# Value pieces of an attention pair spread over eight tile steps, with the splits for the next pair placed in steps 0 to 6

**Profiler page.** The page is one execution under the profiler, slowest core; times in us unless marked ns, Lnnn a source line. Parts: engine busy times, 40 slices in busy tenths (PEclk is TensorE's granted clock), DMA queues, the critical chain, the costliest instruction groups (busy, mean ns, idle before and its releaser), DMA issues. The chain is left out here.

```text
span 1288.8 us, 20531 instructions
## 1 busy us (share of the span) xinstructions
PE 1197.1 (93%) x6960; PEld 1015.2 (79%) x6960; DVE 478.6 (37%) x1005; ACT 499.1 (39%) x941; POOL 466.2 (36%) x538
## 2 busy tenths in 40 slices
PE   5998989989889979999999999999947999999999
PEld 4565555655549869898999989898947999999998
DVE  6666666666643653121211212121216221312311
ACT  4555555556547114333333333333324222222221
POOL 4555555555503015454645545454534000000000
PEclk9999999989999988999999999999987999999999
DMA  5323223232224063433342423433315012011000
GB/s 153 112 71 124 91 79 123 95 102 88 66 75 116 28 238 144 155 103 125 114 138 82 130 93 119 163 112 114 107 55 206 17 58 73 8 65 65 8 25 25
DMA packets 59346, 124.56 MB, mean 97 GB/s; under 512 B 10096, under 2 KB 18288, under 8 KB 59312
## 3 DMA queue, kind: packets, MB, share of 16 engines
q1 hardware_dynamic: 52512, 101.83, 23.3%
q0 software_dynamic: 6800, 22.29, 5.3%
HBM read 102.08 MB, written 22.02 MB: 96 GB/s over the span
## 5 line engine op out<-in xcount | busy, mean ns | idle before, releaser
L1039 POOL TENSOR_TENSOR e_w_lo<-k_w_raw,e_w_hi 128x512 fp32r<-128x512 f32 (+1 forms) x97 | 160.6, 1672 | 76.3 <-ACT e_w_hi L1110 75.4
L1091 PE MATMUL ps<-e_xT_hi,e_w_hi 128*128 128x320 f32 x512 | 158.9, 310 | 0.2 <-issue 0.2
L1091 PE MATMUL ps<-e_xT_lo,e_w_hi 128*128 128x320 f32 x512 | 158.8, 310 | 0.0
L1091 PE MATMUL ps<-e_xT_hi,e_w_lo 128*128 128x320 f32 x512 | 158.7, 310 | 0.0
L499 DVE TENSOR_REDUCE neg_max<-ps 128x1 f32<-128x576 f32 x144 | 109.0, 757 | 124.0 <-PE ps L326 115.9
L1164 DVE SCALAR_TENSOR_TENSOR e_hT_lo<-ps,e_hT_hi 128x320 fp32r<-128x320 f32 x128 | 63.0, 492 | 199.2 <-ACT e_hT_hi L1131 199.2
L1306 PE MATMUL ps<-g_xT_hi,g_w_hi 128*128 128x384 f32 x384 | 129.8, 338 | 3.2 <-DVE g_g_sb L1409 1.8
L1306 PE MATMUL ps<-g_xT_hi,g_w_lo 128*128 128x384 f32 x384 | 129.5, 337 | 0.0
L1306 PE MATMUL ps<-g_xT_lo,g_w_hi 128*128 128x384 f32 x384 | 129.4, 337 | 0.0
L1103 PE MATMUL ps<-e_w_hi,e_hT_hi 128*128 128x512 f32 x320 | 128.2, 401 | 0.0
L1103 PE MATMUL ps<-e_w_hi,e_hT_lo 128*128 128x512 f32 x320 | 125.0, 391 | 0.0
(11 more groups left out here) (201 smaller groups left out, 2345.0 us busy)
## 6 DMA issues: line engine op xcount, KB each, us to landing
k_w_raw<-in_moe_w SPq DMA_DIRECT2D x18, 2048.0 KB, 8.4
a_q_raw<-in_q SPq DMA_DIRECT2D x15, 640.0 KB, 4.4
a_k_raw<-in_k SPq DMA_DIRECT2D x15, 576.0 KB, 5.6
g_y_rows<-y_scratch SPq DMA_DIRECT2D x10, 768.0 KB, 6.1
v_sb<-in_v SPq DMA_DIRECT2D x16, 352.0 KB, 2.9
k_raw<-x_scratch SPq DMA_DIRECT2D x18, 256.0 KB, 2.7
out<-g_o_sb SPq DMA_DIRECT2D x18, 256.0 KB, 2.0
x_scratch<-e_x_rows SPq DMA_DIRECT2D x16, 256.0 KB, 2.3
```

What stands on the lines that cost most here:

```text
L1039: nc.gpsimd.tensor_tensor(lo[:, c, :], raw[:, c, :], as_f32(hi[:, c, :]), ALU.subtract).then_inc(lo_sem, 1)
L1091: last = nc.tensor.matmul(ps[:, 2 * (f % 2) + half, 0:HALF], w[:, c, f * P:(f + 1) * P], x[:, c, cols], start=(c == 0 and r == 0), stop=(c ...
```

**Timings so far.**

- time, median of 3 runs: 1288.47 us (1287.28 to 1289.15)
- profiled execution, its own time: 1290.57 us
- span of its profile: 1288.8 us
- granted TensorE clock, mean: 0.966
- TensorE busy (PE): 1197.1 us (93%)
- VectorE (DVE): 478.6 us (37%)
- ScalarE (ACT): 499.1 us (39%)
- Pool: 466.2 us (36%)

**Reference program.**

```python
scores = scale * np.matmul(q, k.transpose(0, 1, 3, 2))      # 4 batches x 8 heads, 576 x 576, head size 64
thresh = np.max(scores, axis=-1, keepdims=True) - tau
scores = np.where(scores >= thresh, scores, -1000000000.0)
scores = scores - np.max(scores, axis=-1, keepdims=True)
attn = np.exp(scores)
attn = attn / (np.sum(attn, axis=-1, keepdims=True) + 1e-09)
x = np.matmul(attn, v)                                       # the change acts up to here
...
# then: a mixture of 8 experts (top 2), and a gated layer (a * b) @ w3 @ w_out
```

**Patch.** TensorE: pieces 0 and 1 of a pair's own values move to its steps 7 and 8, the other eight to steps 0 to 4 of the next pair; in each step the order is transposes, scores, values; the output's transposes come in steps 5 and 6. ScalarE copies the output ahead of the step's other copies. VectorE computes the reciprocals in step 3 and normalises in steps 6 and 7, ahead of the mask of the step. Pool's ten splits stand in steps 0 to 6, two each in steps 0, 2 and 3.

```diff
@@ Pool
+            SPLITS = ((0, 1), (2,), (3, 4), (5, 6), (7,), (8,), (9,), (), ())
...
-                        for n in ((0, 1) if t == 0 else (t + 1,)):
+                        for n in SPLITS[t]:
                             split(g + 1, 1 - par, n)
@@ TensorE
-            VALUES = (((0, 0), (0, 1)), ((0, 2), (0, 3)), ((0, 4),), ((1, 0), (1, 1)), ((1, 2), (1, 3)), ((1, 4),))
+            OWN = {7: ((0, 0),), 8: ((0, 1),)}
+            LATE = {0: ((0, 2),), 1: ((0, 3), (0, 4)), 2: ((1, 0),), 3: ((1, 1), (1, 2)), 4: ((1, 3), (1, 4))}
...
+                before = not (first and par == 0)
                 for t in range(TPP):
-                    before = not (first and par == 0)
                     if t > 0:
                         transposes(g, par, t - 1)
                     elif before:
                         transposes(g - 1, 1 - par, PACK)
-                    pieces = VALUES[t] if before and t < len(VALUES) else ()
-                    for x in pieces[:1]:
-                        values(g - 1, late, 1 - par, *x, first=first)
                     if not (last and par == 1 and t + 2 >= TPP):
                         scores(step_of(g, t, 2)[0], parity(par, t, 2), (t + 2) % TPP, first and t + 2 < TPP)
-                    for x in pieces[1:]:
-                        values(g - 1, late, 1 - par, *x, first=first)
-                    if before and t == 6:
-                        out_main(g - 1)
-                    if before and t == 7:
-                        out_tail(g - 1)
+                    for x in OWN.get(t, ()):
+                        values(g, it, par, *x, first=not before)
+                    if before:
+                        for x in LATE.get(t, ()):
+                            values(g - 1, late, 1 - par, *x)
+                        if t == 5:
+                            out_main(g - 1)
+                        if t == 6:
+                            out_tail(g - 1)
...
-            for pieces in VALUES:
+            for pieces in LATE.values():
                 for x in pieces:
                     values(g, ITS - 1, 1, *x)
@@ ScalarE
+                    if before and t in (2, 5):
+                        o_copy(g - 1, t // 3, first and par == 1)
                     if t > 0:
                         copies(g, par, t - 1, first)
                     elif before:
                         copies(g - 1, 1 - par, PACK)
                     if not (last and par == 1 and t + 1 >= TPP):
                         exponent(step_of(g, t, 1)[0], parity(par, t, 1), (t + 1) % TPP)
-                    if before and t in (2, 5):
-                        o_copy(g - 1, t // 3, first and par == 1)
@@ VectorE
                         maximum(*step_of(g, t, 1))
+                    if not (first and par == 0):
+                        if t == 3:
+                            reciprocals(g - 1, 1 - par)
+                        if t == 6:
+                            norm_main(late, 1 - par, first)
+                        if t == 7:
+                            norm_tail(g - 1, 1 - par)
                     mask(g, par, t, first)
-                    if not (first and par == 0):
-                        if t == 5:
-                            reciprocals(g - 1, 1 - par)
-                        if t == 7:
-                            norm_main(late, 1 - par, first)
-                        if t == 8:
-                            norm_tail(g - 1, 1 - par)
```

**Forecast.** TensorE was taken to pace attention except in each pair's last steps. Saving 2.52 us less net costs gave about 2.2 us a pair, 33 us over 15 pairs, plus 1 us drain: 1288.5 - 34 = 1254, range 1243 to 1267.

**After the run.** Faster: a run takes 4.9% less time than it did.

The changed kernel took 1224.97 us (1223.58 to 1226.55), against 1288.81 us of the kernel before in the same comparison: a ratio of 0.951 with a 95% interval of 0.949 to 0.952. The profiled execution took 1225.5 us, its profile spans 1223.7 us, 65.1 us less than the one before. As the diff has it, the ten value pieces of a pair stand in seven steps, its own 7 and 8 and then 0 to 4 of the next pair, not in eight as the title says.

What follows compares the result with a forecast made beforehand.

Steps and rivals of the forecast that it cites:

- the order of the products: Attention steps: tail waits cost 0.7 to 0.9 us a pair, normalisation 0.1 to 0.2; fewer switches return 0.5 to 0.7.
- the price of a pair: One attention pair, read from one timeline stretch, takes 232.21 - 210.32 = 21.89 us.
- The two waits that vanish: TensorE's attention waits for k_lo and for the normalisation go: 1.78 + 0.74 = 2.52 us a pair saved.
- The tail waits: Scores behind transposes wait for ScalarE's tail copy, 0.23 us each; three or four more cost 0.7 to 0.9 us a pair.
- Fewer switches: TensorE in attention changes less often between values and other products, returning 0.5 to 0.7 us a pair.
- The normalisation ahead of the mask: VectorE's normalisation (0.68 us), placed before the mask, may show for 0.1 to 0.2 us a pair.
- The rival: In attention, five tail waits of 0.23 us and a 0.68 us norm cost 3 us a pair: 1296 us, chance 0.04.

**Why it was faster by nearly twice what was predicted.**

The prediction was 1254 us (1243 to 1267), a gain of 34 us; the kernel took 1224.97 us, a gain of 63.8 us, and lies 18 us under the range. The direction and the main mechanism, the two waits that go, were right. Of the 29 us between forecast and time, about 16 are a term that the sum did not have, the lower clock, and about 14 are a term with the wrong sign, the order of the products.

**The main cause.** TensorE waited in every pair of heads but the last for Pool to finish the last split of the next pair's keys (`k_lo`), up to 1.79 us at a time when it had nothing else to do. With only Pool's splits placed earlier, and all else as before, the kernel took 1248.9 us: 39.7 of the 64 us come from that. Splits back in their old steps in the otherwise changed kernel cost 34.2 us. The wait itself, 1.6 to 1.8 us in each of 15 pairs, makes 26 us, and the lower clock that followed it 16.7 us (below); together that is 3 us more than the 39.7 us.

**The step that failed: the price of a pair.** The prediction took 21.89 us as the time of a pair, from one stretch of the timeline, counted what idle time would go, and left TensorE's busy time at what it was but for fewer switches. That stretch was one of the four short periods among fourteen; the ten others took 23.3 to 23.5 us. In those the clock granted to TensorE fell to the 1.2 GHz level (a mean of 0.52 between 193.2 and 196.7 us) soon after it had idled for `k_lo`, and four value products took 1.23 us instead of 0.71. This term of 1.56 us in ten periods, 16 us, is missing from the sum. It is shown, not only argued: with the wait kept and its idle time filled with twelve useless products the kernel ran in 1271.9 us, 16.7 us faster than before, at granted clock 1.00 in attention and with every period at 21.8 to 21.9 us. The wait is not the whole condition for a dip: in the otherwise changed kernel with Pool's splits in their old steps it lasted 1.90 us, and in the profiled execution the clock fell in only two of fourteen periods. What decides there stays open. The Trainium skill's page "TensorE: Matmul & The Clock Gate", section "HAM oscillation — how this bites in real kernels", describes a kernel in which every wait outlasts the burst of products before it, and the clock is down again for every burst. The traces agree that the clock falls again and again with waits between products, and that it stays up without them: its mean between 100 and 300 us was 0.94 before and is 1.00 after. They differ in the size of the wait: here it was 1.78 us in a period in which TensorE was busy for 20.90 of 23.46 us, and the clock fell all the same, in ten periods of fourteen.

**The two waits that vanish.** Put at 1.78 us for `k_lo` and 0.74 us for the normalisation of the output, 2.52 us a pair together, and kept in full. This was right, or nearly: both are gone from all fourteen periods, and with Pool's splits alone moved the periods are 20.2 us, 1.7 us under the short ones of before. The value pieces that were to fill steps 7 and 8 do so: TensorE is busy for 18.59 of 18.67 us.

**The tail waits: present, but free.** The prediction charged 0.7 to 0.9 us a pair for scores that stand straight behind the transposes and wait for ScalarE's copy of the tail. The waits came, five a pair and 0.19 us each, where there was one before. But transposes with a tail followed by such scores take 0.69 to 0.75 us from start to start, and 0.69 to 0.70 us in the kernel before when values followed (0.63 us in the one step where scores stood ahead of them); going from transposes to values took as long as going to scores with the wait. The charge should have been close to zero, because what a wait costs has to be compared with what stood in its place.

**Fewer switches.** In the old order values stood between transposes and scores; in the new one they mostly stand behind the scores, two pieces in a row in three steps, so the kind of product changes less often. Put at a gain of 0.5 to 0.7 us a pair; measured 0.63 us net, as what the waits and the clock leave of the sum (0.8 us from the periods with Pool's splits alone moved, 20.2 us, less the wait of 0.74 us, to 18.66 us): transposes without a tail take 0.41 us when scores follow against 0.59 us when values do, and a second value piece right behind the first takes about 0.5 us instead of 0.64. With the tail waits and the 0.1 to 0.2 us for the normalisation set off against it, the prediction had this part at a loss of about 0.3 us a pair, and it is a gain of 0.63, 0.9 us apart or 14 us in all.

**The normalisation ahead of the mask.** Put at 0.1 to 0.2 us a pair, and 0.15 us is there, though no wait of PE names it and it comes by the PSUM bank of the output and not, as the prediction had it, by the mask. In step 7 of a pair the values start 0.37 us after the last score product, against 0.22 us in its other steps, just after VectorE has scaled the output's tail out of the bank that they write (157.21 to 157.55 us):

```profile
157.21 0.34 DVE L538 TENSOR_SCALAR e_x_rows<-ps,rden 128x128 f32<-128x128 f32 x1
...
157.32 0.29 PE L328 MATMUL ps<-k_lo,q_st 128*128 128x288 f32 x1
...
157.69 0.71 PE L370 MATMUL ps<-pT,v_sb 128*64 128x288 f32 x4
```

**The rival.** The way to end slower, waits on tail copies and on the normalisation adding up to 3 us a pair, did not come about; PE is idle for 0.08 us of a period.

**Where the order matters.** With the new placement but the old order inside a step (values, scores, values) the kernel took 1237.4 us, so the order gives 12.4 us. The larger part, 0.60 of the 0.91 us by which a pair is longer then, is that a value piece in step 7 must wait for VectorE to read the output bank, and in the changed kernel the scores ahead of it cover all but 0.15 us of that wait.

**What to carry to other kernels.**

Measure the period of a repeated loop over all its turns before pricing one: a single stretch can be the lucky case, and two sizes of period with equal work point to the clock. An idle gap on TensorE can cost more than its length, so a row's busy time before and after the gap belongs in the sum, and filling the gap with useless products tells in one run how much is the clock's. A wait that a reorder exposes is priced against the change of product that it replaces, start to start, not by its own length.

**What the runs showed of the hardware beyond expectation.**

- A wait of 1.78 us, with one of 0.74 us that ended 0.9 us before it began, was followed, 1.4 us after it ended, by a fall of the granted clock to its lower level (from about 193.2 to 196.7 us in the period shown). In the period from 232.21 us the fall came only 0.4 us after the wait's end (0.51 between 237.6 and 241.0 us). Ten of fourteen periods were longer by about 1.5 us.
- The wait of 0.73 us alone, once a period, left the clock at 1.00 (Pool's splits alone moved).
- Twelve useless products in place of each wait for `k_lo` made the kernel 16.7 us faster.
- After transposes, TensorE starts score products (128x128 weights) 0.36 to 0.41 us after the transposes' start, and value products (64-column weights) 0.53 to 0.59 us after it, with no wait recorded by PE in either case.
